# Routed experts: small remainders as 32-slot fp32 tiles, and the first rows fetched earlier

**Profiler page.** One profiled execution on the slowest core, in us unless ns is written; L12 is line 12 of the kernel. 1 busy time (PEld: TensorE's weight loads), 2 busy tenths in 40 slices (PEclk: granted clock), 3 DMA queues, 4 the chain that ended last, 5 costly groups with the idle time before them and its releaser, 6 DMA issues.

```text
span 562.1 us, 12936 instructions
## 1 busy us (share of the span) xinstructions
PE 543.2 (97%) x5252; PEld 464.1 (83%) x5252; DVE 309.9 (55%) x491; ACT 271.1 (48%) x464; POOL 217.7 (39%) x217
## 2 busy tenths in 40 slices
PE   5999999999999999999899999999999999999994
PEld 4898999899999996788788888888888888888883
DVE  5677787799966542845165555422655556622221
ACT  3465656676883315535255555323555556422221
POOL 2089999999999604473100010000100000001000
PEclk9999999999999999999999999999999999999998
DMA  8374747452400000098346665311566655311110
GB/s 302 114 255 130 231 141 237 130 184 85 161 2 0 1 1 1 1 308 264 104 156 213 226 211 189 122 46 38 174 208 229 212 188 176 125 38 37 54 39 22
DMA packets 30384, 75.22 MB, mean 134 GB/s; under 512 B 3199, under 2 KB 3455, under 8 KB 30336
## 3 DMA queue, kind: packets, MB, share of 16 engines
q1 hardware_dynamic: 23680, 58.78, 32.5%
q0 software_dynamic: 3200, 9.46, 4.4%
q10 hardware_dynamic: 3456, 6.32, 4.2%
HBM read 57.99 MB, written 17.61 MB: 134 GB/s over the span
## 4 chain that ended last, share of the span: by engine, by line
PE 91%; DVE 4%; DMA 2%; issue 1%; POOL 0%; ACT 0%; SPq 0%; POOLq 0%; DVEq 0%
PE turn L540 10%; PE turn L541 10%; PE turn L542 10%; PE num_ps L540 7%; PE num_ps L541 7%; PE num_ps L542 7%; PE kv_ps L588 6%; PE pair_ps L549 6%; PE num_ps L607 5%; PE pair_ps L756 3%; PE pair_ps L540 3%; PE pair_ps L542 3%; PE pair_ps L541 3%; PE turn L515 3%; PE turn L749 2%; PE turn L523 1%
## 5 line engine op out<-in xcount | busy, mean ns | idle before, releaser
L491 POOL DMA_INDIRECT out_rows<-o_sb,meta_cur x22 | 25.2, 1144 | 260.9 <-DVE o_sb L1197 260.9
L465 POOL TENSOR_TENSOR gate<-gate,tap 128x576 f32<-128x576 f32 x64 | 93.8, 1465 | 5.3
L1188 DVE TENSOR_TENSOR h_t<-pair_ps,h_t 128x512 fp32r<-128x512 f32 x44 | 30.4, 692 | 112.3 <-ACT h_t L974 112.3
L1051 DVE TENSOR_TENSOR wts<-stage,wts 128x1024 fp32r<-128x1024 f32 x64 | 75.7, 1219 | 10.6 <-ACT wts L917 10.6
L540 PE MATMUL turn<-wts,h_t 128*128 128x512 f32 x176 | 73.3, 416 | 0.0
L540 PE MATMUL num_ps<-wts,y_t 128*128 128x512 f32 x176 | 71.7, 407 | 0.4 <-DVE y_t L1179 0.4
L917 ACT CAST wts<-stage 128x1024 fp32r<-128x1024 f32 x64 | 65.1, 1049 | 12.6 <-PE turn L542 10.9
L541 PE MATMUL turn<-wts,h_t 128*128 128x512 f32 x176 | 69.6, 396 | 0.0
L542 PE MATMUL turn<-wts,h_t 128*128 128x512 f32 x176 | 69.5, 395 | 0.0
L541 PE MATMUL num_ps<-wts,y_t 128*128 128x512 f32 x176 | 69.5, 395 | 0.0
L542 PE MATMUL num_ps<-wts,y_t 128*128 128x512 f32 x176 | 69.4, 395 | 0.0
(11 more groups left out here) (170 smaller groups left out, 1050.4 us busy)
## 6 DMA issues: line engine op xcount, KB each, us to landing
stage<-in_w SPq DMA_DIRECT2D x64, 512.0 KB, 4.9
kq_t<-in_kq SPq DMA_DIRECT2D x15, 576.0 KB, 6.2
sorted_rows<-padrow SPq DMA_DIRECT2D x9, 771.0 KB, 5.7
ysl<-sorted_rows ACTq DMA_DIRECT2D x24, 257.0 KB, 2.7
v_sb<-in_v_aug SPq DMA_DIRECT2D x16, 325.0 KB, 3.2
wout_t<-in_w_out_t SPq DMA_DIRECT2D x1, 1024.0 KB, 9.2
wval_sb<-in_w_val SPq DMA_DIRECT2D x1, 1024.0 KB, 9.9
wout_sb<-in_w_out SPq DMA_DIRECT2D x1, 1024.0 KB, 5.5
```

The lines of the kernel that those rows point to most:

```text
L465: nc.gpsimd.tensor_tensor(g, g, tap[:, t % 2, :], ALU.add).then_inc(conv_step, 1)
L1051: nc.vector.tensor_tensor(lo, whole, hi.bitcast(F32), ALU.subtract).then_inc(signal, 1)
```

**Old kernel.**

- time, median of 3: 563.31 us (562.62 to 563.57)
- the profiled execution's own time: 563.88 us
- span of its trace: 562.1 us
- mean granted TensorE clock: 0.996 of full
- PE busy: 543.2 us (97%)
- DVE busy: 309.9 us (55%)
- ACT busy: 271.1 us (48%)
- POOL busy: 217.7 us (39%)
- chain that ended last, share of PE: 91%

**Task.**

```python
# attention with feature maps phi(x) = [exp(p - max|p|), exp(-(p - max|p|))], p = x @ w_phi; x: (4, 576, 512)
gate = sigmoid(causal depthwise conv of x, 5 taps)
x = (gate * (x @ w_val)) @ w_out
# routed experts: E = 8, F = 1024
logits = x @ w_gate
hold = sigmoid(x @ w_local) >= 0.5          # token keeps the expert of the token before it
e = previous expert if hold else argmax(logits)
out = softmax(logits)[e] * (relu(x @ w1[e]) @ w2[e])
```

**Modification.** An expert after the first gets its tile count as if it had 32 slots fewer (at least one tile). Up to 32 tokens beyond the whole tiles go to 32 slots of the expert's own behind the sorted array. They are computed ahead of the expert's first tile, straight from the unsplit fp32 weight chunks, with the features cut in four groups that sit side by side on the partitions. The weight chunks therefore stay longer, in a ring of 12 buffers, and all 8 chunks of the next expert are split in an expert's first tile (chunks 0 to 5) and behind its last (6 and 7). The first tile's rows are fetched when the token tiles that can hold them have landed, and the scatters count their landings one by one with at most three in flight.

```diff
-        def each_expert(eng, tile, split=None):
+        FEW_UP, FEW_TURNED, FEW_DOWN = 1, 2, 3
+        def of_few(e, what):
+            return 3 * (e - 1) + what
+        def each_expert(eng, tile, left_out=None, split=None, begin=None):
             first = 0
             for e in range(E):
                 last = eng.value_load(ends_i[0:1, e:e + 1], min_val=e + 1, max_val=MAXT - (E - 1 - e))
                 at = 2 * CPU * (e + 1)
-                more = split is not None and e + 1 < E
-                tile(e, first, True, range(at, at + CPU) if more else [])
-                if more:
-                    with eng.If(last > first + 1):
-                        tile(e, first + 1, False, range(at + CPU, at + 2 * CPU))
-                        with eng.If(last > first + 2):
-                            with eng.Fori(first + 2, last) as t:
-                                tile(e, t, False, [])
+                chunks = list(range(at, at + 2 * CPU)) if split is not None and e + 1 < E else []
+                if e == 0:
+                    tile(e, first, True, False, chunks)
+                else:
+                    few = eng.value_load(few_i[0:1, e:e + 1], min_val=0, max_val=1)
+                    with eng.If(few > 0):
+                        (begin or tile)(e, first, True, True, chunks)
                     with eng.Else():
-                        for i in range(at + CPU, at + 2 * CPU):
-                            split(i)
-                else:
-                    with eng.If(last > first + 1):
-                        with eng.Fori(first + 1, last) as t:
-                            tile(e, t, False, [])
+                        left_out(e)
+                        (begin or tile)(e, first, True, False, chunks)
+                    if begin:
+                        tile(e, first, True, None, chunks)
+                with eng.If(last > first + 1):
+                    with eng.Fori(first + 1, last) as t:
+                        tile(e, t, False, False, [])
+                for i in chunks[6:]:
+                    split(i)
                 first = last
+        def ring_slot(i):
+            return i % STAGES if i < 2 * CPU else (i - 2 * CPU) % RING
+        def landed(eng, i):
+            q = ring_slot(i)
+            if i < 2 * CPU:
+                times = i // STAGES + 1
+            else:
+                times = (2 * CPU // STAGES if q < STAGES else 0) + (i - 2 * CPU) // RING + 1
+            eng.wait_ge(ring_in[q], 16 * times)
...
+            def place_free(i):
+                q = ring_slot(i)
+                if i < 2 * CPU + STAGES:
+                    if i >= STAGES:
+                        sp.wait_ge(w_lo, i - STAGES + 1)
+                elif i < 2 * CPU + RING:
+                    if q == STAGES:
+                        sp.wait_ge(conv_step, (2 * TAPS - 1) * PAIRS)
+                        sp.wait_ge(arrived, TT)
+                    if q == RING - 1:
+                        sp.wait_ge(few_turned, FEWT)
+                else:
+                    old = i - RING
+                    sp.wait_ge(w_lo, old + 1)
+                    sp.wait_ge(few_pe, of_few(old // (2 * CPU), FEW_UP if old % (2 * CPU) < CPU else FEW_DOWN))
...
+            def load_few():
+                sp.wait_ge(arrived, TT)
+                rows = sorted_rows[SLOTT * P:(SLOTT + FEWT) * P, :]
+                sp.dma_start(few_rows[:], rows[:, 0:C].rearrange("(s p) d -> p s d", p=P)).then_inc(few_in, 16)
+                for g in range(GRP):
+                    sp.dma_start(few_meta[g * FEW:(g + 1) * FEW, :, :],
+                                 rows[:, C:ROW].rearrange("(e p) d -> p e d", p=FEW)).then_inc(few_meta_in, 16)
...
+            def load_first_rows():
+                sp.wait_ge(g_hi, TT)
+                sp.wait_ge(g_lo[0], POOL_LO)
+                sp.wait_ge(g_lo[1], TT - POOL_LO)
+                sp.wait_ge(rt, RT_FIRST)
+                needed = sp.value_load(needed_i[0:1, 0:1], min_val=1, max_val=TT)
+                sp.wait_ge(arrived, needed)
+                sp.dma_start(ysl[:], sorted_rows[0:P, :]).then_inc(slot_in, 16)
+            def load_second_rows():
+                sp.wait_ge(arrived, TT)
+                sp.wait_ge(yt_copy, 1)
+                sp.dma_start(ysl[:], sorted_rows[P:2 * P, :]).then_inc(slot_in, 16)
             for i in range(2 * CPU * E):
+                if i == 2 * CPU:
+                    load_first_rows()
+                if i == 2 * CPU + STAGES:
+                    load_second_rows()
+                    load_few()
                 load_chunk(i)
...
+            def all_arrived(t):
+                pool.wait_ge(scattered[t % SENT], 16 * (t // SENT + 1))
+                pool.sem_inc(arrived, 1)
             for t in range(TT):
                 pool.wait_ge(y_read, t + 1)
+                if t >= SENT:
+                    all_arrived(t - SENT)
                 nc.gpsimd.indirect_dma_start(out=sorted_rows, out_offset=bass.IndirectOffsetOnAxis(pos_i[:, t:t + 1], 0),
-                                             in_=ytok[:, t, :], in_offset=None).then_inc(scattered, 16)
+                                             in_=ytok[:, t, :], in_offset=None).then_inc(scattered[t % SENT], 16)
+            for t in range(TT - SENT, TT):
+                all_arrived(t)
...
-            total = pool.value_load(ends_i[0:1, E - 1:E], min_val=E, max_val=MAXT)
+            out_parts = out.rearrange("b s (g d) -> (b s g) d", g=GRP)
             pool.sem_inc(o_free, 1)
-            with pool.Fori(0, total) as t:
-                pool.wait_ge(o_read, t + 2)
-                pool.sem_inc(passed, 1)
-                nc.gpsimd.indirect_dma_start(out=out_rows, out_offset=bass.IndirectOffsetOnAxis(meta_cur[:, 0:1].bitcast(I32), 0),
-                                             in_=o_sb[:], in_offset=None, bounds_check=TOK - 1,
-                                             oob_is_err=False).then_inc(out_done, 16)
-                pool.wait_ge(out_done, t * 16 + 16)
-                pool.sem_inc(o_free, 1)
+            first = 0
+            for e in range(E):
+                last = pool.value_load(ends_i[0:1, e:e + 1], min_val=e + 1, max_val=MAXT - (E - 1 - e))
+                if e >= 1:
+                    pool.wait_ge(few_o_ok, e)
+                    nc.gpsimd.indirect_dma_start(out=out_parts, out_offset=bass.IndirectOffsetOnAxis(few_to[:, e:e + 1], 0),
+                                                 in_=few_o[:], in_offset=None, bounds_check=GRP * TOK - 1,
+                                                 oob_is_err=False).then_inc(few_out, 16)
+                with pool.Fori(first, last) as t:
+                    pool.wait_ge(o_read, t + 2)
+                    pool.sem_inc(passed, 1)
+                    nc.gpsimd.indirect_dma_start(out=out_rows, out_offset=bass.IndirectOffsetOnAxis(meta_cur[:, 0:1].bitcast(I32), 0),
+                                                 in_=o_sb[:], in_offset=None, bounds_check=TOK - 1,
+                                                 oob_is_err=False).then_inc(out_done, 16)
+                    pool.wait_ge(out_done, t * 16 + 16)
+                    pool.sem_inc(o_free, 1)
+                first = last
...
+            def turn_few():
+                pe.wait_ge(few_in, 16)
+                for s in range(FEWT):
+                    for c in range(CT):
+                        ins = nc.tensor.transpose(few_ps[s][:, c * P:(c + 1) * P], few_rows[:, s, c * P:(c + 1) * P], ident[:])
+                    ins.then_inc(few_turned, 1)
+            few_ps = [kv_ps, mix_ps]
+            def few_up(e):
+                pe.wait_ge(few_y_ok, FEWT)
+                if e >= 2:
+                    pe.wait_ge(few_act, 2 * (e - 1))
+                    pe.wait_ge(few_o_ok, e - 1)
+                w = F // GRP
+                at = e % GRP * FEW
+                for c in range(CT):
+                    landed(pe, 2 * CPU * e + c)
+                    for g in range(GRP):
+                        ins = nc.tensor.matmul(kv_ps[g * FEW:(g + 1) * FEW, 0:w], few_y[:, e // GRP, c, at:at + FEW],
+                                               ring[ring_slot(2 * CPU * e + c)][:, g * w:(g + 1) * w],
+                                               start=(c == 0), stop=(c == CT - 1))
+                ins.then_inc(few_pe, 1)
+            def few_turn(e):
+                pe.wait_ge(few_act, 2 * (e - 1) + 1)
+                for i in range(F // GRP // P):
+                    ins = nc.tensor.transpose(mix_ps[:, i * P:(i + 1) * P], few_h[:, i * P:(i + 1) * P], ident[:])
+                ins.then_inc(few_pe, 1)
+            def few_down(e):
+                pe.wait_ge(few_act, 2 * e)
+                w = C // GRP
+                for kk in range(KT):
+                    i = 2 * CPU * e + CPU + kk // (KT // CPU)
+                    landed(pe, i)
+                    at = kk % (KT // CPU) * C
+                    rows = kk % (KT // GRP) * P + kk // (KT // GRP) * FEW
```

(228 more changed lines are left out.)

12 lines of the change are left out of this document (9 added, 3 removed).

**Predicted.** TensorE was taken to set the time from the expert stage's start to its last store; -7.5 + 5 - 15 + 4 + 2 = -11.5 us gave 552 us, 8 in 10 between 542 and 561.

**After the run.** Change in run time: -4.0%.

The changed kernel takes 540.64 us (median of 4 runs, 539.25 to 541.18) where the kernel before takes 563.15 us: a ratio of 0.9597, with a 95% interval of 0.9576 to 0.9618. That is 22.5 us less. The forecast was 552 us, in a range of 542 to 561: the direction was right, the gain was twice as large, and the time lies 1.4 us under the range.

What follows compares the result with a forecast made beforehand.

Steps and rivals of the forecast that it cites:

- how many remainders there are: Expert stage: the last expert has a remainder, one or two others expected; 2.3 small tiles in all, 15 us saved.
- The price of a small tile: Expert stage: some 4 us of matmuls and 2 us of hand-overs, 6 us instead of 12.5 for a whole tile.
- The start of the stage: Ahead of the expert stage: fetching first rows early leaves about 2.4 us between the stages, so about 7.5 us go.
- What the first tile gives back: First expert tile: TensorE stalls for second and remainder rows, with late rounding of the second expert's weights behind, 5 us.
- Late weight splits: Four later expert starts: the last two weight chunks are rounded late, about 1 us at each, 4 us in the sum.
- The last store: End of the expert stage: the last store becomes a full one and costs 2 us.
- The strongest rival: Whole kernel: one small tile, fp32 matmuls not overlapping (about 15 us each), first tile stalling 10 us; near 569 us; slower 0.08.

**Why the prediction was wrong in size.**

**The main cause of the outcome.** The gain comes from four whole tiles of 12.5 us that became small tiles which add 5.4 to 5.8 us each: 50 - 22 = 28 us. With the small tiles alone switched off, the kernel took 567.8 us, 4.2 us more than the kernel before; with two of the four it took 555.7 us; with all four, 540.6 us. Everything else in the change, taken together, cost a little: without small tiles the first product came 7.7 us sooner, but the first two tiles took 3.6 us more and waits behind weight splits 6.1.

**The step that failed: how many remainders there are.** The forecast took one small tile as certain, from the 51 KB that the last store moved, guessed "one or two" of the others, and multiplied 6.5 us by 2.3, which gave 15 us. There are four, and they gave 28. Of the 13 us between, 11 come from the number (1.7 small tiles more at 6.5 us) and 2 from the price (7.0 us each); the forecast missed by 11.4 us. The number stood in the trace of before, and the forecast did not use it. The output stores leave out padding, they alone use the software queue in this stage, and a window's list of queues gives its bytes (queue, packets, MB, share of the engines). For the kernel before, in the 11 us (the last 6.1) behind the stores at 331.00, 443.72, 468.58, 543.55 and 556.04 us, in this order:

```profile
q0 software_dynamic: 80, 0.06, 1.7%
...
q0 software_dynamic: 80, 0.04, 1.3%
...
q0 software_dynamic: 80, 0.01, 0.6%
...
q0 software_dynamic: 80, 0.26, 6.3%
...
q0 software_dynamic: 80, 0.05, 2.6%
```

A whole tile is 0.26 MB, and 32 rows of 2 KB are 0.066 MB. Of the 22 stores exactly four moved 0.06 MB or less; the next smallest moved 0.19. That counts four small tiles before anything is run: with 4 x 6.5 = 26 us for the 15, the sum would have been 540.8 us. That this lies within 0.2 us of the measured time is luck: the other terms are off by 0.6 to 2.7 us and partly cancel. A window by engine shows only the total of all transfers, in which weight loads hide the store in three of the four cases; the packets, 80 for every store, tell nothing.

**The price of a small tile was nearly right.** It was put at 6 us, 4 of matmuls and 2 of hand-overs. It takes 5.2 us from its first matmul to the next tile's, 3.9 of them matmuls, and adds 5.4 to 5.8 us to the spacing of the tiles where it can be read alone (at three of the four). The forecast rested on the logits matmuls of the same width, which overlap. That they do so here too is shown by a run with one of the four column groups alone: the first layer took 1.91 us instead of 1.93, the second 1.93 instead of 1.95, and the kernel 540.7 us, no less than with four. The Trainium skill, "TensorEngine Tiling (Array Packing)", sections "Theoretical Speedup" and "Key Properties", gives a speedup of up to four times for a dimension of at most 32, since narrow tiles of the array load weights and multiply independently; this case's trace agrees, four groups in 1.93 us against 1.91 for one.

**The start of the stage was nearly right.** The forecast had 7.5 us for fetching the first rows before the last scatters land. The first product moved from 278.89 to 271.99 us, 6.9; 0.7 of that is the last W_out product, which starts that much earlier in this trace. From that product to the first of the stage it was 10.2 us before and is 3.9 now, and 3.3 in the four runs of variants that keep the early fetch. With the rows fetched late again, and the filler of the kernel before, the kernel took 548.1 us, 6.7 us more by the ratios. TensorE still does filler matmuls for 2.8 us from 269.39 on, while the rounded y is ready at 270.99 and the first product starts at 271.99; that last microsecond looks like filler, which was not tried. It may be worth little: in the four variants that start sooner, the wait for the remainder rows is 1.0 to 1.3 us instead of 0.4.

**What the first tile gives back was put too high.** Its stall for the second rows and the remainder rows, with the late weights of the second expert behind it, was put at 5 us. The first tile came out 1.9 us longer (0.9 us of turning the remainder rows, 0.4 us of waiting for them, the rest not separated). In the tile behind it, where VectorE's half of the hidden layer comes after five splits of the next expert's weights, the second layer waits 0.6 us. That tile's interval, with expert 1's small tile in it, is 6.3 us over; if the small tile adds 5.4 as the shortest of the others, 0.9 is left for the weights: 2.8 us in all. At most three scatters were in flight, but the second rows still arrived in time.

**Late weight splits were put too low.** Named were the last two weight chunks, split behind an expert's last tile, with 1 us at each of four expert starts, 4 us in all. The intervals between tiles after the first expert's show 6.7 us over: 2.8 us at the starts of experts 2 and 6, which follow an expert with a single whole tile, and 1.0 us at the start of expert 3. The two named chunks do stand in front of VectorE's half of the hidden layer there, but not alone. In front of the 1.8 us wait at each of experts 2 and 6 VectorE does three splits, then the two late ones, then three of the next expert. In the kernel without small tiles the two late ones and three more cost 1.0 us at each of six expert starts, and moving the third of those three behind the hidden layer removed all six waits and 4.9 us. So it is the whole row of splits in front of the hidden layer that makes VectorE late, and the forecast named two of them. In the kernel with small tiles no order of the splits was tried against another, so the share of each in its 6.7 us stays open.

**The last store** was put at 2 us more, as it now carries a full tile; it took 0.8 us more.

With the sizes that the trace gives, -6.9 + 2.8 - 28.0 + 6.7 + 0.8 = -24.6 us, where the two spans differ by 24.7. The strongest rival, a slower kernel with only one small tile, matmuls that do not overlap (15 us) and a stall of 10 us in the first tile, fell on all three points: four small tiles, 3.9 us, 2.8 us.

**What to carry to other kernels.**

Where a gain is a price times a number and the number depends on the data, read the number first: bytes by queue, store by store, tell how full each tile is, even when other transfers run beside it. Remainders of a tiled loop are cheap as narrow fp32 tiles when their output columns can be split over groups that run side by side, here 5.2 us for up to 32 rows, 1.3 of them for the turn and the hand-overs between two short layers, in place of 12.5. When side work (here weight splits) is packed into fewer slots of an engine that also feeds the bottleneck, look at what stands directly in front of the feeding instruction: in the kernel without small tiles one split too many there cost 1.0 us at each of six expert starts, and behind it nothing.

**What the hardware showed that was not expected.**

The narrow fp32 matmuls overlap almost completely: a quarter of them took 99% of the time of all (1.91 of 1.93 us, 1.93 of 1.95 us), and the weight loads overlap as well. In the second layer the 16 loads of one group, 110 ns each, keep the load path busy for 1.7 us in each small tile, and the 64 loads of four groups, also 110 ns each, for 1.7 us too.
